# Turning the mixed block by VectorE's square transposes and a DRAM scratch, and another order of work in the head

**Trace summary.** One profiled execution on the slowest core, in us unless ns is written; L12 is line 12 of the kernel. 1 busy time (PEld: TensorE's weight loads), 2 busy tenths in 40 slices (PEclk: granted clock), 3 DMA queues, 4 the chain that ended last, 5 costly groups with the idle time before them and its releaser, 6 DMA issues.

```text
span 1313.0 us, 20487 instructions
## 1 busy us (share of the span) xinstructions
PE 1259.5 (96%) x6016; PEld 1069.2 (81%) x6016; DVE 1157.2 (88%) x1770; ACT 1199.4 (91%) x1940; POOL 977.1 (74%) x712
## 2 busy tenths in 40 slices
PE   1989999999999999999999999999999999999987
PEld 1668888888888888888888888888888888888765
DVE  6989988889998888988888998888989888898798
ACT  2479999999999999999999999999999999999987
POOL 5688797877879777788877878887787978744533
PEclk9999999999999999999999999999999999999989
DMA  8311000000100101010010101001010010000000
GB/s 191 100 34 34 1 28 20 12 33 12 33 0 12 33 12 33 0 45 0 12 33 12 33 0 33 13 12 33 12 33 0 12 33 12 1 1 13 1 12 13
DMA packets 12256, 31.57 MB, mean 24 GB/s; under 512 B 1220, under 2 KB 7490, under 8 KB 11712
## 3 DMA queue, kind: packets, MB, share of 16 engines
q1 hardware_dynamic: 11936, 31.19, 7.8%
q10 hardware_dynamic: 288, 0.00, 0.0%
HBM read 24.89 MB, written 6.29 MB: 24 GB/s over the span
## 4 chain that ended last, share of the span: by engine, by line
PE 89%; DVE 7%; POOL 1%; issue 1%; DMA 1%; ACT 0%; SPq 0%; DVEq 0%; POOLq 0%
PE acc L437 24%; PE hid L410 9%; PE hid L411 9%; PE hid L412 9%; PE hid L413 8%; PE hid L414 8%; PE acc L419 4%; PE acc L418 4%; PE acc L422 4%; PE acc L420 4%; PE acc L421 4%; DVE work L577 1%; DVE work L663 1%; DVE work L564 1%; DVE hid L571 1%
## 5 line engine op out<-in xcount | busy, mean ns | idle before, releaser
L272 POOL TENSOR_TENSOR g_lo<-g,g_hi 128x512 fp32r<-128x512 f32 x256 | 335.9, 1336 | 172.3 <-ACT g_hi L317 171.0
L287 POOL TENSOR_TENSOR work<-work 128x512 f32<-128x512 f32 x256 | 332.7, 1300 | 140.2 <-ACT work L374 137.8
L437 PE MATMUL acc<-down,work 128*128 128x192 f32 x2048 | 378.8, 328 | 7.6 <-DVE work L577 7.6
L437 PEld LDWEIGHTS acc<-down,work 128*128 128x128 f32 x2048 | 343.5, 190 | 38.9 <-DVE work L577 20.9
L410 PE MATMUL hid<-in_hi,up_hi 128*128 128x512 f32 x512 | 239.2, 467 | 13.4 <-DVE g L613 5.0
L613 DVE TENSOR_TENSOR g<-hid,g 128x512 f32<-128x512 f32 x256 | 174.7, 689 | 58.5 <-ACT g L346 57.2
L659 DVE TENSOR_TENSOR work<-work,hid 128x512 f32<-128x512 f32 x256 | 174.6, 682 | 56.9 <-ACT work L370 55.3
L374 ACT ACTIVATE work<-work,slope 128x512 f32<-128x512 f32 x256 | 208.0, 812 | 0.0
L412 PE MATMUL hid<-in_hi,up_lo 128*128 128x512 f32 x512 | 203.7, 398 | 0.0
L411 PE MATMUL hid<-in_lo,up_hi 128*128 128x512 f32 x512 | 203.5, 398 | 0.0
L413 PE MATMUL hid<-in_tail,up_tail_hi 128*128 128x512 f32 x512 | 203.3, 397 | 0.0
(11 more groups left out here) (75 smaller groups left out, 2041.0 us busy)
## 6 DMA issues: line engine op xcount, KB each, us to landing
x_rows<-in_x SPq DMA_DIRECT2D x14, 960.0 KB
out<-res SPq DMA_DIRECT2D x16, 384.0 KB, 2.3
work<-in_moe_w_in SPq DMA_DIRECT2D x2, 1024.0 KB, 11.3
work<-in_moe_w_in SPq DMA_DIRECT2D x4, 512.0 KB, 14.2
taps<-in_weight_gen SPq DMA_DIRECT2D x16, 112.0 KB, 2.0
work<-in_moe_w_out SPq DMA_DIRECT2D x1, 1536.0 KB, 23.8
down<-in_moe_w_out SPq DMA_DIRECT2D x1, 1536.0 KB, 10.3
x_rows<-in_x SPq DMA_DIRECT2D x1, 768.0 KB
```

The lines of the kernel that those rows point to most:

```text
L272: nc.gpsimd.tensor_tensor(g1_lo[:, cc, :], g1[:, cc % G_SLOTS, :], g1_hi[:, cc, :].bitcast(F32), ALU.subtract).then_inc(lo1_ready, 1)
L287: nc.gpsimd.tensor_tensor(quad[:, jj % W_SLOTS, :], quad[:, jj % W_SLOTS, :], lin[:, jj % A_SLOTS, :], ALU.mult).then_inc(q_ready, 1)
L437: mm = nc.tensor.matmul(acc2[:, t // 2, t % 2 * D:(t % 2 + 1) * D], acts[:, t * P:(t + 1) * P], down2[:, c, :], start=(c == 0 and t % 2 == ...
```

**Timings so far.**

| | us |
|---|---|
| median of 3 runs (lowest to highest) | 1313.93 (1312.36 to 1315.22) |
| the profiled execution, its time | 1314.82 |
| its span in the profile | 1313.0 |

**Computes.**

```python
w = weight_gen - max(weight_gen, axis=-1)            # (2, 4096, 8 heads, 7 taps)
w = exp(w); w = w / (sum(w, axis=-1) + 1e-9)
y[b, s, h, g] = sum_k w[b, s, h, k] * x_pad[b, s + k, h, g]   # 6 zero rows ahead; D = 192
h = y @ w_in1;  g = h - tanh(h);  z = g @ w_out1     # 192 -> 2048 -> 192
h = z @ w_in2
P = a0 + a1*h + a2*h^2 + a3*h^3
Q = 1 + |b0|*|h| + |b1|*h^2
out = (P / (Q + 1e-6)) @ w_out2                      # 2048 -> 192, 8192 tokens
```

**Modification.** Blocks 1 to 15 are turned without TensorE. VectorE transposes the mixed block in squares of 32 x 32 into a tile `mixed_t` (one instruction for each of the four tokens of a partition). A DMA stores the tile to a scratch in DRAM. After the last up-projection of the block before, eight DMAs fetch it so that channels lie on partitions: four into `in_lo`, and two copies of two into `mid_rest`. ScalarE and VectorE make high and low parts from there, at chunks 4 and 5 of the second loop of half 1. The tokens of a block stand in another order, so the result is stored by four DMAs. Block 0 is still turned by TensorE.

In the head, w_in1 is loaded, cast and split in three pieces (columns 0 to 511, 512 to 1023, 1024 to 2047). VectorE mixes block 0 alone, starting with the tap that needs the partition's own rows only, and makes all low parts of w_in1. TensorE runs 24 transposes of the identity ahead of the turn of block 0 and 12 behind it, whose results are not used. The casts of w_out1 and the tap work of block 1 move into the first loop of block 0.

```diff
--- before.py
+++ after.py
-        eng.tensor_tensor(mixed[:, own], total, product, ALU.add).then_inc(finished, 1)
+        eng.tensor_tensor(total, total, product, ALU.add).then_inc(finished, 1)
         return
     if j % 2 == 0 and j > 0:
         eng.wait_ge(step, base + j)
         eng.tensor_tensor(total, total, product, ALU.add).then_inc(step, 1)
         return
+    first_block = isinstance(blk, int) and blk == 0
     if j == 0:
         eng.wait_ge(taps_ready, blk + 1)
-        eng.wait_ge(block_in, block_loads(blk))
-        wait(eng, finished, blk)
+        if first_block:
+            eng.wait_ge(own0_in, 16)
+        else:
+            eng.wait_ge(block_in, block_loads(blk))
+        wait(eng, turned, blk)
+    if first_block and j == 1:
+        eng.wait_ge(block_in, block_loads(0))
     if k >= 3:
         eng.wait_ge(step, base + 2 * k - 3)
     n_heads = (tokens.stop - tokens.start) * H
-    tap = taps[:, tokens.start * H:tokens.stop * H, k:k + 1].to_broadcast([P, n_heads, G])
-    rows = x_rows[:, tokens.start + k:tokens.stop + k, :].rearrange("p t (h g) -> p (t h) g", g=G)
+    kk = LOOK - k if first_block else k
+    tap = taps[:, tokens.start * H:tokens.stop * H, kk:kk + 1].to_broadcast([P, n_heads, G])
+    rows = x_rows[:, tokens.start + kk:tokens.stop + kk, :].rearrange("p t (h g) -> p (t h) g", g=G)
     dst = total if j == 0 else product
...
                       ALU.subtract).then_inc(done or up_ready[i], 1)
+def by_token(tile):
+    return tile.rearrange("p (a t i) -> p t a i", t=TPB, i=SQ)
 block = ctx.enter_context(nc.Block())
...
-    sp.dma_start(raw_up[:, 0, :], w_in1[0:P, :]).then_inc(raw1_in, 16)
-    for half in range(2):
-        sp.dma_start(raw_up[half * D1:(half + 1) * D1, 1, :], w_in1[P:D, :]).then_inc(raw1_in, 16)
+    for cols, landed in ((FIRST_COLS, raw1_in), (SECOND_COLS, raw1_second_in), (REST_COLS, raw1_rest_in)):
+        for half in range(2):
+            sp.dma_start(raw_up[half * D1:(half + 1) * D1, 1, cols], w_in1[P:D, cols]).then_inc(landed, 16)
+        sp.dma_start(raw_up[:, 0, cols], w_in1[0:P, cols]).then_inc(landed, 16)
...
             sp.wait_ge(res_ready, n - 1)
-            sp.dma_start(out_runs[:, bass.ds((n - 2) * (TPB * D), TPB * D)], res[:, :]).then_inc(stored, 16)
+            for t in range(TPB):
+                sp.dma_start(out_runs[:, bass.ds(((n - 2) * TPB + t) * D, D)].rearrange("(a i) d -> i a d", i=SQ),
+                             res[t * SQ:(t + 1) * SQ, :].rearrange("i (a d) -> i a d", d=D)).then_inc(stored, 16)
         if known(n, 0, NB - 2):
...
+            sp.wait_ge(turned, n + 2)
+            sp.dma_start(turned_rows, mixed_t[:, :]).then_inc(turned_stored, 16)
+            sp.wait_ge(hid1_ready, (n + 1) * NC)
+            sp.wait_ge(turned_stored, 16 * (n + 1))
+            for b_ in range(D // SQ):
+                squares = turned_rows[:, b_ * P:(b_ + 1) * P].rearrange("(a j) x -> j a x", j=SQ)
+                if b_ < P // SQ:
+                    sp.dma_start(in_lo[0][b_ * SQ:(b_ + 1) * SQ, :].bitcast(F32).rearrange("j (a x) -> j a x", x=P),
+                                 squares).then_inc(in1_landed, 16)
+                else:
+                    for first in (0, D1):
+                        row = first + b_ * SQ - P
+                        sp.dma_start(mid_rest[row:row + SQ, :].rearrange("j (a x) -> j a x", x=P),
+                                     squares).then_inc(in1_landed, 16)
     iterations(sp, body)
-    sp.wait_ge(stored, 16 * NB)
+    sp.wait_ge(stored, 16 * TPB * NB)
 @block.gpsimd
...
     pool.wait_ge(mixed_ready, 1)
-    pool.wait_ge(share_ready, 1)
     nc.gpsimd.memset(x_rows[:, 0:LOOK - TPB, :], 0.0).then_inc(cleared, 1)
-    weight_low(nc.gpsimd, 0, raw_up, cols=REST_COLS, done=up_rest_ready, pieces=2)
     def first_low(n, half, cc):
         i = n * NC + half * HALF + cc
...
     iterations(pool, body)
...
+    def input_high_0():
+        act.wait_ge(turned, 1)
+        nc.scalar.copy(by_token(in_hi[0][:, :]),
+                       hid[:, 2, :].rearrange("p (t a i) -> p t a i", t=TPB, i=SQ)).then_inc(split1_hi, 1)
+        nc.scalar.copy(by_token(in_tail[0][0:D1, :]),
+                       hid[0:D1, 3, :].rearrange("p (t a i) -> p t a i", t=TPB, i=SQ)).then_inc(split1_hi, 1)
     def input_high(blk):
-        act.wait_ge(turned, blk + 1)
-        nc.scalar.copy(in_hi[0][:, :], hid[:, 2, :]).then_inc(split1_hi, 1)
-        nc.scalar.copy(in_tail[0][0:D1, :], hid[0:D1, 3, :]).then_inc(split1_hi, 1)
+        act.wait_ge(in1_landed, blk * LANDED)
+        nc.scalar.copy(in_hi[0][:, :], in_lo[0][:, :].bitcast(F32)).then_inc(split1_hi, 1)
...
-    act.wait_ge(raw1_in, 48)
-    for cols in (FIRST_COLS, REST_COLS):
+    def weight_high_0(cols, landed):
+        act.wait_ge(landed, 48)
         nc.scalar.copy(up_tail_hi[0][:, cols], raw_up[:, 1, cols]).then_inc(up_hi_ready[0], 1)
         nc.scalar.copy(up_hi[0][:, cols], raw_up[:, 0, cols]).then_inc(up_hi_ready[0], 1)
-    input_high(0)
-    act.wait_ge(raw_down_in, 16)
-    nc.scalar.copy(down1_hi[:, :, :], raw_down[:, :, 0:P]).then_inc(down1_hi_ready, 1)
-    nc.scalar.copy(down1_tail[:, :, 0:D1], raw_down[:, :, P:D]).then_inc(down1_hi_ready, 1)
-    taps_exp(1)
+    weight_high_0(FIRST_COLS, raw1_in)
+    input_high_0()
+    weight_high_0(SECOND_COLS, raw1_second_in)
+    weight_high_0(REST_COLS, raw1_rest_in)
     def body(n):
...
+                if isinstance(n, int) and n == 0 and half == 0:
+                    if cc == 1:
+                        act.wait_ge(raw_down_in, 16)
+                        nc.scalar.copy(down1_hi[:, :, :], raw_down[:, :, 0:P]).then_inc(down1_hi_ready, 1)
+                    if cc == 2:
+                        taps_exp(1)
+                    if cc == 3:
+                        nc.scalar.copy(down1_tail[:, :, 0:D1], raw_down[:, :, P:D]).then_inc(down1_hi_ready, 1)
...
+                if half == 1 and cc == 4 and has1(n + 1):
                     input_high(n + 1)
                 if has1(n) and has2(n - 1) and cc == 0:
                     first_high(n, half, HALF - 1)
...
-                        if half == 1 and has1(n + 1):
-                            act.wait_ge(in1_ready, n + 2)
                     elif 1 <= cc < HALF - 1 or last(n):
                         act.wait_ge(g2_ready, j - 2)
                     nc.scalar.activation(reciprocal_of(n - 1, jj - 1), lin[:, jo, :], ACT.Exp,
...
+    def warm(times):
+        for _ in range(times):
+            nc.tensor.transpose(hid[:, 0, 0:P], ident[:, :], ident[:, :])
     pe.wait_ge(ident_ready, 2)
+    pe.wait_ge(mix_done, MIX_STEPS - 5)
+    warm(24)
     pe.wait_ge(mixed_ready, 1)
-    pe.wait_ge(share_ready, 1)
-    turn(mixed)
+    turn_0()
+    warm(12)
     pe.wait_ge(up_ready[0], 2)
...
                     if isinstance(n, int) and n == 0 and half == 0 and cc == 4:
+                        pe.wait_ge(up_second_ready, 2)
+                    if isinstance(n, int) and n == 0 and half == 1 and cc == 0:
                         pe.wait_ge(up_rest_ready, 2)
                     up(0, half * HALF + cc, first_bank(cc), hid1_ready)
...
-                    pe.wait_ge(g1_ready, n * NC + HALF + 7)
-                    pe.wait_ge(mixed_ready, n + 2)
-                    turn(mixed)
                 if last(n) and half == 0 and cc < LAG2:
...
 def _(dve):
+    def input_low_0():
+        dve.wait_ge(split1_hi, 1)
+        nc.vector.tensor_tensor(by_token(in_lo[0][:, :]), hid[:, 2, :].rearrange("p (t a i) -> p t a i", t=TPB, i=SQ),
+                                by_token(in_hi[0][:, :].bitcast(F32)), ALU.subtract)
+        dve.wait_ge(split1_hi, 2)
+        nc.vector.tensor_tensor(by_token(in_tail[0][D1:P, :]),
+                                hid[0:D1, 3, :].rearrange("p (t a i) -> p t a i", t=TPB, i=SQ),
+                                by_token(in_tail[0][0:D1, :].bitcast(F32)), ALU.subtract).then_inc(in1_ready, 1)
     def input_low(blk):
         dve.wait_ge(split1_hi, 2 * blk + 1)
-        nc.vector.tensor_tensor(in_lo[0][:, :], hid[:, 2, :], in_hi[0][:, :].bitcast(F32), ALU.subtract)
+        nc.vector.tensor_tensor(in_lo[0][:, :], in_lo[0][:, :].bitcast(F32), in_hi[0][:, :].bitcast(F32),
+                                ALU.subtract)
         dve.wait_ge(split1_hi, 2 * blk + 2)
-        nc.vector.tensor_tensor(in_tail[0][D1:P, :], hid[0:D1, 3, :], in_tail[0][0:D1, :].bitcast(F32),
+        nc.vector.tensor_tensor(in_tail[0][D1:P, :], mid_rest[D1:P, :], in_tail[0][D1:P, :].bitcast(F32),
                                 ALU.subtract).then_inc(in1_ready, 1)
+    def squares(blk, t):
+        if t == 0:
+            dve.wait_ge(mixed_ready, blk + 1)
+            wait(dve, in1_landed, (blk - 1) * LANDED)
+        turning = nc.vector.transpose(mixed_t[:, :].rearrange("p (b t i) -> p t b i", t=TPB, i=SQ)[:, t, :, :],
+                                      mix_sum[:, t * D:(t + 1) * D].rearrange("p (b i) -> p b i", i=SQ))
+        if t == TPB - 1:
```

(118 more changed lines are left out.)

2 lines of the change are left out of this document (removed).

**Forecast.** TensorE was taken to set the pace from the second block on, busy for all 77.00 us of a middle stretch. Sum: 1314 - 13.2 (turn) - 5 (head) - 1.2 (warming) + 1.5 (added costs) = 1296 us, range 1291 to 1304.

**Outcome.** Change in run time: +5.6%.

| | before | after |
|---|---|---|
| median, us (4 runs each) | 1313.14 | 1386.90 |
| lowest to highest | 1311.93 to 1315.22 | 1386.24 to 1387.19 |
| span of the profiled execution | 1313.0 | 1384.4 |
| mean granted clock of TensorE | 0.997 | 0.972 |

The ratio is 1.0562, with a 95% interval of 1.0549 to 1.0575: slower by 73.8 us, where 18 us less had been forecast.

What follows compares the result with a forecast made beforehand.

Steps and rivals of the forecast that it cites:

- the turn's eight transposes: TensorE's turn of each block: 0.44 + 0.44 = 0.88 us, taken off for 15 of 16 blocks, so 13.2 us go.
- both have room in 77 us: VectorE and ScalarE in a middle block: with the added work 68.3 + 1.5 = 69.8 and 73.6 of 77 us.
- four square transposes: VectorE's added work per block, estimated at 0.3 to 0.4 us each from its rate in the mixing.
- The way through DRAM: A store and eight loads per block, with half of a second loop to hide in before ScalarE asks for it.
- The strongest rival named in the prediction: VectorE's squares or late landing stall TensorE 1.6 us in each of 15 blocks, about 1320 us; slower given 0.03.
- The head: Start of the kernel: first matmul near 25.5 instead of 30.43, 5 us earlier, plus 1.2 us from warming TensorE.
- no slow start: Warming TensorE in the head: some six first matmuls go from 0.43 to 0.24 us apart, 1.2 us gained.
- VectorE's steps: Block 0's mixing by VectorE alone: about 0.95 us a step for 768 columns, starting near 10, mixed near 22.5 us.
- the 77.0 us a block of the prediction: Time of a middle block after the change, restated in a follow-up as 77.0 to 77.3 us.

**Why the prediction was wrong.**

The prediction gave 1296 us, 1291 to 1304. It took the turn's eight transposes off TensorE, 0.88 us a block, and held VectorE and ScalarE to have room for their part. The kernel took 1386.9 us against 1313.1 before.

- **What failed is "both have room in 77 us".** It set the busy time of a whole block (68.3 and 73.6 of 77 us) against the added work, counted four square transposes as that work, and put at nothing that the two subtractions move and get other inputs. The work was put into one loop, the second of half 1, and there was no room there. In 19 us of that loop, before the change, ScalarE was busy for 18.70 and VectorE for 17.85, and the product that TensorE takes at the loop's last down-projection was ready 0.13 us ahead of need. Before, the casts and subtractions stood at chunk 0, four chunks ahead of the first down-projection of the loop. The change put them at chunks 4 and 5, one behind the other. The way through DRAM was hidden in the middle blocks, as forecast: the cast at chunk 4 did not wait for it. (For chunk 0 the data comes some 0.5 us late: in a middle block the last load was issued by 550.35 us and lands about 1.9 us later, and ScalarE is through with chunk 0 at 551.8. No run had that place.)

- **The main cause of the measured 73.8 us is the two subtractions that VectorE makes for the low part of the fetched block.** With these alone left out the kernel took 1321.9 us against 1386.9, which is 65.0 of the 73.8 us. They cost in three ways. (1) Both inputs now lie in SBUF, where one lay in PSUM before. One of them met GpSimd's mixing add and took 2.24 us instead of 0.69. (2) Their place: they add to a chain without slack, and TensorE waits 3.35 us in a block for one product (1.55 of it from the meeting with GpSimd). (3) Behind that wait TensorE's clock was granted at 0.58 of full speed for 4 us in one such block, matmuls 0.43 us apart instead of 0.24. In eight of 13 blocks TensorE was at the next down-projection after 5.2 to 5.4 us and in five after 6.4 to 6.6, where 3.74 is usual behind such a wait at full clock: 2.0 us a block in the mean. Of the measured 83.2 us a block, 77.9 - 0.88 + 3.35 + 2.0 = 82.4 are so accounted for; the other 0.8 are not assigned.

- **The shares.** With GpSimd's mixing steps moved away from the subtractions, and nothing else, the kernel took 1345.3 us, 41.6 less. The wait that went is 13 x 1.55 = 20 us. Nearly all of the rest is the clock: it fell behind the wait in all 13 blocks of the changed kernel, at 26 us in sum, and behind the shorter wait in four, at 1.6 us each, which makes some 20 us. That split is worked out from the traces; no run had the wait of 3.35 us without the lower clock. With only the place moved from chunks 4 and 5 to chunk 1 it took 1355.4. With both moved it took 1339.0, as VectorE's last quotients then met GpSimd's mixing, and its first subtraction still met another GpSimd instruction. With the early place and nearly all mixing in that loop left out it took 1326.0. The shares overlap and do not add up.

- **The strongest rival named in the prediction was of this kind** (VectorE's squares or a late landing stall TensorE by 1.6 us in each block, 1320 us), but with another culprit and too small. The squares took 0.33 to 0.37 us each, as estimated. In the kernel with the subtractions left out they run as changed, and so do the DRAM traffic and ScalarE's late casts. There a block takes 78.27 us, where 77.9 less the 0.88 of the turn would be 77.0; so these three together cost some 1.3 us a block. They were not separated by a run; in the trace 0.67 us of it are TensorE's waits behind ScalarE's casts. Landing was late only once: TensorE waited 6.57 us for block 1, started it 1.8 us later than before and ran its first matmuls at the lower clock. That slow start cost nothing more: at the first down-projection of the second MLP it is still 1.8 us behind (102.80 us against 100.97).

- **The head was right in direction and too large.** The prediction gave it 6.2 us. The first matmul came 3.6 us earlier, at 26.81 us where 25.5 was forecast, and with no slow start: VectorE's steps took 0.96 us, about as estimated, and the first began at 9.21, but the second waited 2.05 us for x to land. VectorE, which now makes all the low parts of the weights, was waited for in block 0 for longer (2.27 and 2.56 us). With the new head alone the kernel took 1311.0 us, a ratio of 0.9989 (0.9978 to 1.0000): about 1 us.

- **The arithmetic closes** on the two profiled executions, whose spans differ by 71.4 us. Block 1 starts 1.8 us later. At the last down-projection of the loop, in the first block with the wait of 3.35 us, TensorE is 5.3 us behind (158.13 us against 152.82). From there twelve blocks take 83.2 instead of 77.9 us each, 63.6 us, and one 4.0 us more than before. The last block gains 2.4 back, and the end, with four stores instead of one, adds 1.0: 71.5 us.

Left open: what a kernel would take that has the early place and no collision and computes everything. None of the runs is that kernel, and the 77.0 us a block of the prediction was not reached in any.

**What to carry to other kernels.**

Ask for room in the stretch in which the work is put, not in the average over a block: a window of 19 us showed at once what the 77 us hid, and so does the time by which the last product is ahead of its reader (0.13 us). When an operand moves from PSUM to SBUF, count what the instruction will meet: here a subtraction with both inputs in SBUF and GpSimd's add went in turns, 2.24 us instead of 0.69 and 2.33 instead of 1.83. And on a TensorE that is full otherwise, count what a wait costs through the clock: here 3.35 us of it in every block cost 2.0 us more in the mean.

**What the runs showed of the hardware.**

- A VectorE instruction with both inputs in SBUF took 0.69 us with no GpSimd instruction beside it, and 1.34, 1.94, 2.24 and (another instruction) 2.00 us with one. GpSimd's add of 128x768 took 2.33 instead of 1.83 us when it came second. The square transposes (one SBUF input) took 0.33 to 0.37 us in all 60 cases, also beside GpSimd's work: in one block it ran subtractions from 540.41 to 545.46 us, and the four squares in that time took 0.36 to 0.37 us. The page "SBUF — State Buffer" of the Trainium skill, section "Who interferes with whom", says that an instruction with at most one SBUF input, outside the 2-port modes, does not contend, and these cases agree.
- After 3.35 us without a matmul the granted clock of TensorE fell to the 1.2 GHz level, 0.58 of full speed in the mean of the next 4 us; behind waits of 2.4 to 2.5 us it fell in nine of 13 blocks, behind 1.80 us in four of 14 (0.68 in one) and not in the others (1.00), and behind 1.17 to 1.26 us in none of 13. The page "TensorE: Matmul & The Clock Gate" of the Trainium skill, section "What's actually happening", says that activity releases a throttle that is the default; both agree with that.
- A store of 384 KB to DRAM landed after 2.3 us, and each of the eight loads of 64 KB after 1.9. Issuing these took SyncE 0.42 to 0.44 us each, 3.6 us in a row, which is longer than any one of them flew.
